# Gated recurrence, top-1 mixture of experts and a gated feed-forward: slots under four conditions, the order of the first gated blocks, and one subtraction on another engine

## The edit

SLOTS becomes 16, the extra slots in pairs: an outer loop of four passes, each with the condition `m * 2 + E < slots` around an inner loop of two slots. t_count is rounded up to 8 plus an even number, for which VectorE's single copy at the end of the table becomes three instructions. In group 0 TensorE makes a(0), a(1), b(0), b(1) and goes on with f = 2; b(0) and b(1) each count for ab_done. The subtraction for f = 7 of each group moves from GpSimd to VectorE, behind the group's last product, with a semaphore of its own (last_pl_done); pl_done then counts seven in a group.

```diff
-SLOTS = E + (NTOK - 1) // SW
+SLOTS = E + 2 * -(-((NTOK - 1) // SW) // 2)
...
-        with sp.Fori(E, SLOTS) as t:
-            with sp.If(t < slots):
-                slot(t)
+        with sp.Fori(0, (SLOTS - E) // 2) as m:
+            with sp.If(m * 2 + E < slots):
+                with sp.Fori(0, 2) as u:
+                    slot(m * 2 + E + u)
...
-            for f in range(KF):
+            for f in range(KF - 1):
                 low_product(g * KF + f)
...
+        def up(g, f, half):
+
+            acc = (b_a, b_b)[half][f % 2]
+            for k in range(KD):
+                w = [slice(f * DM + k * P, f * DM + (k + 1) * P), slice(k * FF + f * P, k * FF + (f + 1) * P)][half]
+                mm = three(acc[:], w_hi[:, half, w], w_lo[:, half, w], m_hi[:, k, :], m_lo[:, k, :],
+                           k == 0, k == KD - 1)
+            return mm
 
         def group(g):
-            for f in range(KF):
+            if isinstance(g, int):
+                pe.wait_ge(m0l_done, slots)
+                pe.wait_ge(wl_done, slots * KF + 1)
+                up(g, 0, 0)
+                pe.wait_ge(wl_done, slots * KF + 2)
+                up(g, 1, 0)
+                pe.wait_ge(xl_done, slots * KD + KD)
+                pe.wait_ge(wl_done, slots * KF + KF)
+                up(g, 0, 1).then_inc(ab_done, 1)
+                up(g, 1, 1).then_inc(ab_done, 1)
+            for f in range(2 if isinstance(g, int) else 0, KF):
                 need(pe, pr_done, g * KF + max(f - 1, 0))
...
+                if f == 0:
                     pe.wait_ge(ml_done, g)
...
+                up(g, f, 0)
+                up(g, f, 1).then_inc(ab_done, 1)
...
                         pe.wait_ge(ph_done, g * KF + (f + 1))
-                        pe.wait_ge(pl_done, g * KF + (f + 1))
+                        if f < KF - 1:
+                            pe.wait_ge(pl_done, g * (KF - 1) + (f + 1))
+                        else:
+                            pe.wait_ge(last_pl_done, g + 1)
...
-        dve.tensor_copy(t_count[:, 0:1], last_slot[0:1, E - 1:E]).then_inc(table_done, 1)
+        link(dve.tensor_scalar(col(0)[:, 0:(SLOTS - E) // 2], slot_no[0:1, E:SLOTS:2, 0], last_slot[0:1, E - 1:E], None,
+                               ALU.is_lt))
+        link(dve.tensor_reduce(col(1)[:, 0:1], col(0)[:, 0:(SLOTS - E) // 2], AXX, ALU.add))
+        dve.tensor_scalar(t_count[:, 0:1], col(1)[:, 0:1], 2.0, float(E), ALU.mult, ALU.add).then_inc(table_done, 1)
...
-                need(dve, pl_done, g * KF + max(f - 1, 0))
+                need(dve, pl_done, g * (KF - 1) + max(f - 1, 0))
                 dve.tensor_tensor(prod[:, f % 2, :], b_b[f % 2][:], a_sb[:, f % 2, :], ALU.mult).then_inc(pr_done, 1)
+            dve.wait_ge(ph_done, g * KF + KF)
+            low(p_lo[:, KF - 1, :], prod[:, (KF - 1) % 2, :], p_hi[:, KF - 1, :]).then_inc(last_pl_done, 1)
```

More of the change, by code:

```diff
@@ L281, in build @@
         "mh_done", "ml_done", "ab_done", "as_done", "pr_done", "ph_done", "pl_done"))
-    o_done, os_done, g2_done = sem("o_done"), sem("os_done"), sem("g2_done")
+    o_done, os_done, g2_done, last_pl_done = sem("o_done"), sem("os_done"), sem("g2_done"), sem("last_pl_done")
     stored = [sem(f"stored{r}") for r in range(4)]
@@ L814, in _ @@
             slot(t)
-        with pe.Fori(E, SLOTS) as t:
-            with pe.If(t < slots):
-                slot(t)
-        def group(g):
-            for f in range(KF):
-                need(pe, pr_done, g * KF + max(f - 1, 0))
[L823 to L827, removed]
-                    pe.wait_ge(ml_done, g)
[L829 to L837, removed]
+        with pe.Fori(0, (SLOTS - E) // 2) as m:
+            with pe.If(m * 2 + E < slots):
+                with pe.Fori(0, 2) as u:
+                    slot(m * 2 + E + u)
@@ L984, in _ @@
             slot(t)
-        with act.Fori(E, SLOTS) as t:
-            with act.If(t < slots):
-                slot(t)
+        with act.Fori(0, (SLOTS - E) // 2) as m:
+            with act.If(m * 2 + E < slots):
+                with act.Fori(0, 2) as u:
+                    slot(m * 2 + E + u)
         def split_m(g):
@@ L1317, in _ @@
             slot(t)
-        with dve.Fori(E, SLOTS) as t:
-            with dve.If(t < slots):
-                slot(t)
+        with dve.Fori(0, (SLOTS - E) // 2) as m:
+            with dve.If(m * 2 + E < slots):
+                with dve.Fori(0, 2) as u:
+                    slot(m * 2 + E + u)
         dve.wait_ge(gi_landed, 16)
```

## The computation

```python
for t in range(S):
    state = f[:, :, t, :, None] * state + einsum(k[t], v[t])
    y[:, :, t] = einsum(q[t], state)
...
for e in range(E):
    h = np.maximum(x[mask] @ w1[e], 0.0)
    out[mask] = gate_w[mask, None] * (h @ w2[e])
...
a = x @ w1
b = x @ w2
h = a * b @ w3
return (h @ w_out)
```

## Where the time went without the edit

| | |
|---|---|
| median of 3 runs | 761.31 us (760.79 to 761.64) |
| profiled execution | 764.95 us |
| its span, first to last instruction | 763.2 us |
| granted TensorE clock, mean | 0.985 |
| PE busy | 724.4 us (95%) |
| DVE / ACT / POOL busy | 322.9 / 281.6 / 212.5 us |

### Its profile

One profiled execution on the slowest core, in us unless ns is written; L12 is line 12 of the kernel. 1 busy time (PEld: TensorE's weight loads), 2 busy tenths in 40 slices (PEclk: granted clock), 3 DMA queues, 4 the chain that ended last, 5 costly groups with the idle time before them and its releaser, 6 DMA issues.

```text
span 763.2 us, 13668 instructions
## 1 busy us (share of the span) xinstructions
PE 724.4 (95%) x4832; PEld 646.6 (85%) x4832; DVE 322.9 (42%) x528; ACT 281.6 (37%) x520; POOL 212.5 (28%) x246
## 2 busy tenths in 40 slices
PE   4999999999479999999999989999999999999995
PEld 3999999856279999999999988898988988889885
DVE  5667777557135564564554651211211212112110
ACT  6666666423034354453453542302213022121220
POOL 7656756317700000000000002305224042141341
PEclk9999999999779999999999999999999999999998
DMA  8677885264824453552553451001000000000001
GB/s 252 183 230 212 267 231 136 75 187 152 283 54 125 124 166 96 152 165 82 159 153 100 132 146 55 1 1 41 1 17 24 0 31 10 4 38 0 21 21 41
DMA packets 78542, 79.51 MB, mean 104 GB/s; under 512 B 20688, under 2 KB 66776, under 8 KB 78512
## 3 DMA queue, kind: packets, MB, share of 16 engines
q1 hardware_dynamic: 75184, 68.88, 30.6%
q0 software_dynamic: 3328, 10.25, 3.7%
HBM read 64.09 MB, written 15.02 MB: 104 GB/s over the span
## 4 chain that ended last, share of the span: by engine, by line
PE 68%; issue 15%; POOL 11%; another core or an unknown queue 3%; ACT 1%; DVE 0%; POOLq 0%; DVEq 0%
PE bank L760 9%; PE bank L762 9%; PE bank L761 9%; POOL p_lo L583 7%; PE b_a L760 6%; PE b_a L761 6%; PE b_a L762 6%; PE b_a L620 4%; PE bank L629 3%; PE bank L660 3%; POOL out L588 3%; PE b_a L730 3%; PE bank L669 3%; PE bank L649 3%
## 5 line engine op out<-in xcount | busy, mean ns | idle before, releaser
L583 POOL TENSOR_TENSOR p_lo<-prod,p_hi 128x512 fp32r<-128x512 f32 x48 | 61.5, 1286 | 441.5 <-ACT p_hi L1003 441.5
L1000 ACT COPY a_sb<-b_a 128x512 f32<-128x512 f32 x48 | 28.3, 589 | 222.9 <-PE bank L762 222.9
L1335 DVE TENSOR_TENSOR prod<-bank,a_sb 128x512 f32<-128x512 f32 x48 | 33.2, 692 | 163.9 <-ACT a_sb L1000 163.9
L760 PE MATMUL b_a<-x_hi,w_hi 128*128 128x432 f32 x192 | 69.7, 363 | 15.3 <-DVE w_lo L1230 15.3
L965 ACT ACTIVATE h_hi<-b_a 128x432 fp32r<-128x432 f32 x64 | 34.1, 532 | 120.4 <-PE b_a L762 120.4
L1299 DVE SCALAR_TENSOR_TENSOR h_lo<-b_a,h_hi 128x432 fp32r<-128x432 f32 x64 | 38.9, 607 | 89.6 <-ACT h_hi L965 89.6
L1230 DVE TENSOR_TENSOR w_lo<-w_raw,w_hi 128x768 fp32r<-128x768 f32 x72 | 67.8, 957 | 6.6
L760 PE MATMUL bank<-h_hi,w_hi 128*128 128x432 f32 x192 | 70.1, 365 | 0.0
L761 PE MATMUL b_a<-x_lo,w_hi 128*128 128x432 f32 x192 | 69.5, 362 | 0.0
L762 PE MATMUL b_a<-x_hi,w_lo 128*128 128x432 f32 x192 | 69.4, 361 | 0.0
L762 PE MATMUL bank<-h_hi,w_lo 128*128 128x432 f32 x192 | 68.7, 358 | 0.0
(11 more groups left out here) (199 smaller groups left out, 1433.2 us busy)
## 6 DMA issues: line engine op xcount, KB each, us to landing
w_raw<-sets SPq DMA_DIRECT2D x80, 192.0 KB
w_raw<-sets SPq DMA_DIRECT2D x40, 384.0 KB
ring_all<-qkvf SPq DMA_DIRECT2D x24, 384.0 KB, 4.1
xs<-x_sorted SPq DMA_DIRECT2D x9, 772.0 KB, 6.0
ring_f<-qkvf SPq DMA_DIRECT2D x24, 192.0 KB, 4.0
ring_all<-qkvf SPq DMA_DIRECT2D x24, 192.0 KB, 3.2
x_recurrence<-x_all SPq DMA_DIRECT2D x24, 192.0 KB, 3.6
w_sb<-w_t SPq DMA_DIRECT2D x8, 512.0 KB, 4.9
```

The costliest lines, as they stand in the source:

```text
L583: pool.tensor_tensor(p_lo[:, f, :], prod[:, f % 2, :], p_hi[:, f, :].bitcast(F32), ALU.subtract).then_inc(pl_done, 1)
L760: pe.matmul(acc, a_hi, b_hi, start=first, stop=False, skip_group_check=skip)
L1000: act.copy(a_sb[:, f % 2, :], b_a[f % 2][:]).then_inc(as_done, 1)
L1335: dve.tensor_tensor(prod[:, f % 2, :], b_b[f % 2][:], a_sb[:, f % 2, :], ALU.mult).then_inc(pr_done, 1)
```

## On the chip

Change in run time: -0.59%.

| | before | after |
|---|---|---|
| median | 761.31 us | 756.65 us (756.43 to 757.28, 5 runs) |
| ratio to before | | 0.9941 (95%: 0.9927 to 0.9956) |
| second comparison | 761.51 us | 755.6 us, ratio 0.9927 (0.9913 to 0.9940) |
| profiled execution | 764.95 us, span 763.2 | 756.43 us, span 754.6 |

The forecast was 756.6 us. The last number asks for an explanation as much as the first.

A forecast was written before the change was run, and what follows sets the result against it. TensorE, busy 95% of the span, bounds the kernel, so only holes in its matmuls count. Terms 2.0 + 2.8 = 4.8 us, taken as 4.7, bring 761.31 to 756.6 us; range 754.9 to 759.4.

The forecast's parts named there:

- No extra slot runs; only passing over them costs: Conditional slots: 8 slots are in use, so all seven old conditions and all four new ones are skipped.
- Part 1: Hole before group 0: four skipped conditions of 0.9 us replace seven of 0.80; 2.0 us off, bounds 0 and 2.57.
- Part 2: Group 0's order a(0), a(1), b(0), b(1): gains nothing by itself, keeps about 0.3 us otherwise lost waiting for low pieces.
- Part 3: Last low half on VectorE: 0.49 us lost in each of six groups goes; 2.8 us taken, bounds 0 and 2.9.
- one-after-the-other case: VectorE's subtraction waits for GpSimd's f = 6, ends at 491.87; TensorE can start at 492.02, still ahead of 492.09.
- Routing: Three small instructions replace a copy, VectorE 0.5 us late but hidden by later idle time; costed at nothing, bound 0.5 us.
- The sum: Whole kernel: 2.0 + 2.8 = 4.8 us off, taken as 4.7 for unprofiled runs, giving 756.6 us.
- The sign that I gave: Before the first slot: TensorE's hole stays near 15.3 us if right; longer by over 1 us if wrong.
- (a): Hole before group 0: the trace's releaser, VectorE's w_lo, is right or another cause holds; no gain there, 758.5 us; 8%.
- (b): Last low half: VectorE and GpSimd hold each other up over 0.4 us a group; 759.3 us; 7% together with half gains.
- (c): Skip loops: each skip costs an instruction fetch, two packets of 1.4 us a pass; slower, 767.7 us; 4%.
- (d): Routing's 0.5 us shifts the second set's transfers, lengthening the 15.31 us hole by 2 to 4 us; 759 to 761; 8%.

The follow-up runs named there:

- second comparison: The whole change run again against the kernel before, on the same chip as the runs of its single parts: 755.6 us, ratio 0.9927.
- eight passes: Changed kernel with eight passes of the skipped condition in place of four, on TensorE alone: 760.38 us, ratio 0.9987 to the kernel before.
- part 1 alone: Kernel before with only four conditions in place of seven and the table's three instructions; old block order, GpSimd's eight subtractions: 760.15 us, ratio 0.9980.
- without conditions: Changed kernel with the loops over slots 8 to 15 and their conditions left out on every engine: 756.07 us, ratio 0.9930 to the kernel before.
- part 3 alone: Kernel before with only the last subtraction of each group moved to VectorE: 758.51 us, ratio 0.9961.
- routing experiment: Changed kernel with the table's last value copied as before, without rounding up to a pair: 756.05 us, ratio 0.9930 to the kernel before.

## Looking back

### Why the prediction was right, point by point

- **No extra slot runs; only passing over them costs.** Right; four branch rows, and no body.
- **Part 1.** Right in mechanism (eight passes on TensorE alone, and part 1 alone, show it) and somewhat small in size: 2.0 us forecast, 2.4 measured. The term that was mis-sized is the pass. I added a register instruction of 0.1 us; in the queue the condition's sum stands in the place of a move, as the two rows behind this list show, so it adds about 0.02 us, and a pass takes 0.80 to 0.83 us by the branch rows above, not 0.9. The bound of 2.57 us was nearly reached: without conditions it is only 0.20 us better.
- **Part 2.** Right that the order alone is worth nothing and block 2 doesn't wait. Its value once the hole is closed is 0.6 us, not 0.3: the same term again, since I had left 0.6 us of the hole open.
- **Part 3.** 2.8 us forecast, 2.9 by trace, 3.0 by part 3 alone. VectorE is held up by GpSimd as the case with the two one after the other had it. But it ends 0.55 us after GpSimd's f = 6 (485.98 against 484.14 + 1.29), where I had put 0.1 + 0.69 after; so it is there 0.45 us before it is wanted, where the forecast's one-after-the-other case had 492.09 - 491.87 = 0.22, or 0.07 with the semaphore's way. By the Trainium skill (SBUF — State Buffer, section on who interferes with whom) the later instruction waits out the earlier; the lengthening of 0.25 to 0.34 us agrees in kind, and the 0.55 us, under the 0.69 that the instruction takes by itself, show that not the whole of it stands behind the wait. m_lo, 1.85 to 1.97 us in the groups before, takes 1.76 us in every group, since it no longer meets GpSimd.
- **Routing.** Hidden, as costed.
- **The sum.** The steps make 5.3 us in the traces (2.4 + 2.9), against 4.8 forecast. The 4.7 of the first comparison agrees with the forecast better than with the traces. The second comparison says 5.6 by its ratio, and the change's ten runs, 755.1 to 757.3, spread by more than the difference. So the agreement to 0.05 us is luck; to within 1 us it is not.
- **The profiled execution.** I said that the 3.6 us between the first profiled execution and the median might be register instructions that are slower when recorded, and took 0.1 us off for it. That was wrong: the second profiled execution of before, 761.83 us, lies at its median, and the 3.1 us were a late start of the slots. The sign that I gave, a hole before the first slot that stays near 15.3 us, failed for the same reason: it is 10.99 us with two blocks ahead of it, and 10.69 in the kernel before when profiled again. The forecast of the profiled span, 758.4 us, was 3.8 us too long, most of it by this.
- **Rivals.** (a) fell with part 1 alone and with the eight passes. (b) fell with part 3 alone. (c), a fetch for each skip, fell with the even branches at 0.8 us; the queue of instruction fetches moved 17 packets in both kernels. The Trainium skill (Runtime: NRT & Kernel Launch, section on instruction fetch) has a taken branch stall if its target is outside of the fetched pages; no run here shows such a branch. (d), a longer wait before the first slot, fell with the routing experiment.

TensorE's queue, the move of each pass before and the sum that stands in its place after:

```profile
L815 PEldq MOVE  x8: 29/29/38, 450.0 to 454.8; - x8
```
```profile
L816 PEldq FUSED_REGOPS  x4: 44/47/50, 446.8 to 449.3; - x4
```

### What to carry to other kernels

An engine's queue of branches is work like any other, and it is hidden only as far as the queue runs ahead: here TensorE's began 2.7 us before the last matmul started, and each skipped condition beyond that was 0.8 us on the critical path. When a row says what ended a wait, check that it ended just before the wait did, neither later, as in the earlier trace rows, nor half a microsecond earlier, as with eight passes, and that the waiting instruction needs it at all. When a hole is closed, look at once for the wait behind it: b(0)'s 0.6 us were nothing before part 1 and a quarter of its gain after. And take a second profile of the baseline before a difference of spans is explained.

### What the runs showed that I had not expected

- A TensorE branch over a skipped slot takes 221 ns, and VectorE's for the same loop about a quarter of that:

```profile
L1319 DVEq COMPARE_BRANCH  x7: 62/63/63, 455.2 to 458.3; - x7
```

- In the first profile of before, ScalarE's copy of a finished w34 block started at 212.20, though TensorE's matmuls for that block and the next were through by 198.9. In the changed kernel the copy of the same block started at 192.58. The two rows, before and after:

```profile
212.20 0.48 ACT L950 CAST w_hi<-bank 128x384 fp32r<-128x384 f32 x1 [17.36 <-remote]
```
```profile
192.58 0.48 ACT L963 CAST w_hi<-bank 128x384 fp32r<-128x384 f32 x1 [4.64 <-PE bank L731]
```

  VectorE's w_lo from that block waits for it, and TensorE's first slot matmul for w_lo, so it is what made that execution's slots late. Of fourteen profiles only this one has it, and what held the copy up is open.
- Idle time of 2.6 us before group 0 was followed once by 3 us at 1.2 GHz, and other holes of 2.7 to 3.6 us were not. After an idle wait of 10.4 us or more before or in the first slot, thirteen profiles had the half clock; the one in which TensorE was kept busy had not.
